# Linear attention and two MLPs on one core: other places for state terms, joins and remainders on VectorE, and the fourth pair's rows in 4 transfers

## The edit

The fifth item's state sum and remainder, the third and fourth joins, ScalarE's rounding of the fifth item's output and of the fifth weight piece, and each chunk's last remainder get other places in their engine's order. The rows of the fourth pair move in 4 transfers of 48 rows in the place of 12 of 16 rows; row 3p + t goes to spare partition p of tile t, where before it was row 16t + p, and the rows of the first MLP's weights are laid out on the host to match.

```diff
-MOVES = 4 * KT
+MOVES = 4
...
                     for h in range(2):
-                        lo = HS * h + DH
-                        for t in range(KT):
-                            src = y3[HS * h + TAIL * t:HS * h + TAIL * (t + 1), :]
-                            sp.dma_start(x[lo:lo + TAIL, t, x_cols(chunk)].bitcast(F32), src.bitcast(F32)).then_inc(x_moved, 16)
+                        src, lo = y3[HS * h:HS * h + DH, :], HS * h + DH
+                        sp.dma_start(x[lo:lo + TAIL, :, x_cols(chunk)].bitcast(F32), src.bitcast(F32)).then_inc(x_moved, 16)
...
 # ScalarE
             spline_in(2)
+            split_w1(4)
             spline_hi(2)
+            round_y(4)
             invert(5)
-            split_w1(4)
             spline_in(3)
             spline_hi(3)
-            round_y(4)
             gate_steps(6)
...
 # VectorE
             spline_lo(1)
+            spline_join(2)
             scan(5)
-            spline_join(2)
             spline_lo(2)
+            states(4)
             newton(5)
             scale_queries(5)
+            rest_y(4)
             spline_join(3)
-            rest_y(4)
-            states(4)
             spline_lo(3)
             for n in range(WINDOW, N1):
                 i, stage = window_of(n)
                 if stage == 3:
-                    rest_y(i)
+                    if i % GROUPS != LAST:
+                        rest_y(i)
                     states(i)
...
                 if stage == 2:
+                    if i % GROUPS == LAST:
+                        rest_y(i)
                     newton(i + 1)
                     scale_queries(i + 1)
...
 # host
-                pieces.append(w_in[(6 + h) * DH + TAIL * t:(6 + h) * DH + TAIL * (t + 1)])
+                pieces.append(w_in[(6 + h) * DH + t:(7 + h) * DH:KT])
```

More of the change, by code:

```diff
@@ L1331, in heads_order, with load @@
         def heads_order(chunk):
-            def load(lo, t, first, count):
+            def load(lo, t, rows, count):
                 for b in range(BATCH):
                     tokens = slice(b * SEQ + chunk * CK, b * SEQ + (chunk + 1) * CK)
-                    sp.dma_start(self.x[lo:lo + count, t, b * CK:(b + 1) * CK], xT[first:first + count, tokens]).then_inc(self.x_loaded, 16)
+                    sp.dma_start(self.x[lo:lo + count, t, b * CK:(b + 1) * CK], xT[rows, tokens]).then_inc(self.x_loaded, 16)
             for t in range(KT):
                 for h in range(2):
-                    load(HS * h, t, (2 * t + h) * DH, DH)
-                    load(HS * h + DH, t, (2 * KT + h) * DH + TAIL * t, TAIL)
+                    own, last = (2 * t + h) * DH, (2 * KT + h) * DH
+                    load(HS * h, t, slice(own, own + DH), DH)
+                    load(HS * h + DH, t, slice(last + t, last + DH, KT), TAIL)
         def plain_order(k):
```

## The program it belongs to

```python
def _attn_ref(q, k, v, f_logit):            # 4 x 8 heads, 768 tokens, 48 wide
    f = 1.0 / (1.0 + np.exp(-f_logit))
    for t in range(S):
        state = f[:, :, t, :, None] * state + np.einsum('bhd,bhe->bhde', k[:, :, t], v[:, :, t])
        y[:, :, t] = np.einsum('bhd,bhde->bhe', q[:, :, t], state)
    return y

x = attn_out.transpose(0, 2, 1, 3).reshape(3072, 384)
h = x @ w_in                                 # first MLP: 384 -> 2048 -> 384
g = np.where(h >= 1, h, np.where(h <= -1, 0.0, (h + 1) ** 2 / 4))
x = g @ w_out
h = x @ w_in2                                # second MLP, same sizes
g = (a0 + a1*h + a2*h**2 + a3*h**3) / (1 + |b0| * |h| + |b1| * h**2 + 1e-6)
out = g @ w_out2
```

## Baseline

| | before |
|---|---|
| median of 3 runs | 920.63 us |
| profiled execution, own time | 919.6 us |
| profiled execution, span | 917.9 us |
| TensorE (PE) busy | 888.4 us, 97% |
| VectorE (DVE) busy | 663.6 us, 72% |
| ScalarE (ACT) busy | 632.2 us, 69% |
| GpSimd (POOL) busy | 276.8 us, 30% |
| granted TensorE clock, 50 to 62 us | 0.72 |
| granted TensorE clock, 62 to 100 us | 1.00 |

### Its profile

One profiled execution on the slowest core, in us unless ns is written; L12 is line 12 of the kernel. 1 busy time (PEld: TensorE's weight loads), 2 busy tenths in 40 slices (PEclk: granted clock), 3 DMA queues, 4 the chain that ended last, 5 costly groups with the idle time before them and its releaser, 6 DMA issues.

```text
span 917.9 us, 13209 instructions
## 1 busy us (share of the span) xinstructions
PE 888.4 (97%) x4786; PEld 733.2 (80%) x4786; DVE 663.6 (72%) x813; ACT 632.2 (69%) x821; POOL 276.8 (30%) x202
## 2 busy tenths in 40 slices
PE   4889999999999999999999999999999999999997
PEld 3668878888888888888887887888888888888885
DVE  8866666655655566555344799999889889899884
ACT  5656665566555655654577788888787887887872
POOL 4434510000010000000055385634344244353233
PEclk9989999999999999999999999999999999999999
DMA  7643113112211311110234121001001001000001
GB/s 208 170 115 120 44 35 103 46 35 64 58 35 36 86 50 52 59 40 1 69 104 126 50 66 35 1 35 35 0 34 34 23 11 34 34 0 0 34 0 39
DMA packets 27513, 48.72 MB, mean 53 GB/s; under 512 B 5312, under 2 KB 8384, under 8 KB 27456
## 3 DMA queue, kind: packets, MB, share of 16 engines
q1 hardware_dynamic: 27456, 48.00, 17.3%
HBM read 36.18 MB, written 9.44 MB: 50 GB/s over the span
## 4 chain that ended last, share of the span: by engine, by line
PE 82%; DVE 8%; ACT 4%; issue 4%; POOL 1%; POOLq 0%; DMA 0%; DVEq 0%; SPq 0%; ACTq 0%
PE acc L1143 19%; PE acc L1187 18%; PE h_pair L1126 18%; PE at_pair L1165 10%; PE h_pair L1165 10%; PE at_pair L1066 3%; PE at_pair L1085 2%; DVE growth L846 2%; PE at_pair L1080 2%; DVE g L917 1%; POOL g_lo L546 1%; PE at_bank L1050 1%; DVE probs L885 1%; ACT t L649 1%; ACT t L646 1%
## 5 line engine op out<-in xcount | busy, mean ns | idle before, releaser
L546 POOL TENSOR_TENSOR g_lo<-g,g_hi 128x1024 fp32r<-128x1024 f32 x48 | 116.8, 2434 | 217.1 <-DVE t L946 212.6
L917 DVE SCALAR_TENSOR_TENSOR g<-h_pair,t 128x512 f32<-128x512 f32 x96 | 66.4, 691 | 140.7 <-ACT t L649 140.5
L646 ACT ACTIVATE t<-h_pair,half 128x512 f32<-128x512 f32 x96 | 66.0, 688 | 104.8 <-PE h_pair L1126 103.6
L1126 PE MATMUL h_pair<-x_hi,w_hi 128*128 128x512 f32 x288 | 113.0, 392 | 3.1 <-DVE x_lo L910 2.3
L511 POOL TENSOR_TENSOR k_s<-k_in,growth 128x512 f32<-128x512 f32 x22 | 29.0, 1318 | 287.3 <-DVE growth L846 271.3
L1187 PE MATMUL acc<-g_hi,w_hi 128*128 128x512 f32 x288 | 112.4, 390 | 1.8 <-POOL g_lo L546 1.8
L1126 PE MATMUL h_pair<-x_hi,w_lo 128*128 128x512 f32 x288 | 112.2, 389 | 0.0
L1126 PE MATMUL h_pair<-x_lo,w_hi 128*128 128x512 f32 x288 | 112.1, 389 | 0.0
L1187 PE MATMUL acc<-g_lo,w_hi 128*128 128x512 f32 x288 | 112.1, 389 | 0.0
L1187 PE MATMUL acc<-g_hi,w_lo 128*128 128x512 f32 x288 | 112.0, 389 | 0.0
L1143 PE MATMUL acc<-g_hi,w_hi 128*128 128x512 f32 x264 | 108.0, 409 | 0.0
(11 more groups left out here) (142 smaller groups left out, 2038.7 us busy)
## 6 DMA issues: line engine op xcount, KB each, us to landing
w_raw<-w SPq DMA_DIRECT2D x32, 384.0 KB, 3.9
f_in<-fC SPq DMA_DIRECT2D x48, 96.0 KB, 2.8
k_in<-kC SPq DMA_DIRECT2D x48, 96.0 KB, 2.5
q_in<-qC SPq DMA_DIRECT2D x48, 96.0 KB, 2.2
mlp_out<-o_sb SPq DMA_DIRECT2D x18, 256.0 KB, 2.9
x_raw<-mlp_out SPq DMA_DIRECT2D x6, 768.0 KB, 4.5
outT<-o_sb SPq DMA_DIRECT2D x18, 256.0 KB, 2.0
v_in<-vC SPq DMA_DIRECT2D x22, 192.0 KB, 2.5
```

The costliest lines, as they stand in the source:

```text
L546: nc.gpsimd.tensor_tensor(g2_lo[r][:, :, :], g2[r][:, :, :], g2_hi[r][:, :, :].bitcast(F32), ALU.subtract).then_inc(lo2_ready, 1)
L646: nc.scalar.activation(t1[n % 2][:, :], h1[n % 2], ACT.Relu, scale=0.5, bias=half[:, :]).then_inc(relu1_ready, 1)
L917: nc.vector.scalar_tensor_tensor(out=g1[n % 2][:, :], in0=h1[n % 2], scalar=1.0, in1=t1[n % 2][:, :], op0=ALU.max, op1=ALU.min).then_inc(g ...
L1126: mm = nc.tensor.matmul(h1[n % 2], w[:, at:at + P], x[:, kt, cols], start=(kt == 0 and j == 0), stop=(kt == KT - 1 and j == 2))
```

## Forecast, written ahead of the run

TensorE, busy 97% of the span, was taken as the bound. Gains of 5.7 us (3.5 + 2.8 - 0.6) and 1.7 us summed to 7.4: 920.6 - 7.4 = 913.2 us, range 910.5 to 918.0.

## Measured

About level: a run takes 0.38% less time than it did.

The changed kernel takes 916.7 us (median of 5 runs, 915.78 to 917.12) against 920.54 us for the kernel before (5 runs, 918.63 to 921.02): ratio 0.9962, 95% interval 0.9951 to 0.9974, so 3.8 us less by the medians; the interval stands for 2.4 to 4.5 us. The fastest executions of the two kernels, 915.78 and 918.46 us over all runs here, are 2.7 us apart. The forecast was 913.2 us, 7.4 us less. The profiled execution took 915.96 us with a span of 914.2 us, where the kernel before had 917.9.

The account below looks back on a forecast made before the run.

Parts of the forecast that it names:

- The wait of 3.5 us for the fifth item's state sum goes, and the low clock behind it: At TensorE's transposes, from about 53.0 to 56.51 us: moving the sum before newton(5) saves 3.5 us plus 2.8 at low clock.
- The clock's part: TensorE work behind the 3.5 us wait: score and second-product matmuls lose 2.3 us, four transposes about 0.5 us more.
- A new wait of about 0.6 us before the sixth item's scores: scores(5) waits for the remainder, now behind the sixth item's queries: about 54.0 us against 53.5 for TensorE; 0.6 us left.
- The sum: Over the whole kernel: 5.7 us around the fifth item and 1.7 us at the last remainder make 7.4 us.
- Each chunk's last remainder, moved forward, is worth 1.7 us of its 2.0 us wait: At the second block's start: the remainder moves ahead of some 2 us of newton and queries, gaining 1.7 us.
- The 4 transfers are worth nothing: On SyncE: the transfers only free its queue and already come early enough, so they were given no gain.
- The way to the other side: ScalarE's fifth weight-piece rounding awaits its load, delays the sixth item's queries several us; TensorE waits before scores(5): 921.8 us.

## Looking back

### Why the forecast was right in direction and about twice too large

The forecast was 7.4 us less; 3.8 us less were measured. **The main cause of the shortfall: a second chain, over ScalarE and VectorE, stood right behind TensorE's wait.** It is the run of scan, join, weight rounding, relu and square, queries, remainder and state sum that each attention item needs while TensorE works on four tiles of the first MLP (a window). In the windows behind the fifth item it takes 22.0 us, where TensorE alone needs 20.6. TensorE came 5.3 us ahead at 58 us and gave 1.6 and 1.2 us of it back at 76 and 98 us, waiting for state sums that the chain had not reached.

The start of that chain shows it best. The join of the fifth tile (tile 4), on VectorE, in the kernel before and in the kernel after (start us, us, instruction, idle before and what ended it):

```profile
58.19 0.69 DVE L917 SCALAR_TENSOR_TENSOR g<-h_pair,t 128x512 f32<-128x512 f32 x1 [1.10 <-ACT t L649]
```

```profile
58.59 0.69 DVE L915 SCALAR_TENSOR_TENSOR g<-h_pair,t 128x512 f32<-128x512 f32 x1 [2.48 <-ACT t L647]
```

While TensorE was 3.6 to 5.3 us ahead around it, this join was 0.4 us later than before. The new order gave TensorE its input sooner and gave the two other engines nothing. Before, the chain paused behind this point, as ScalarE waited for the late TensorE. ScalarE's relu and the join of the sixth tile (tile 5) in the kernel before, then the same join in the kernel after:

```profile
65.10 0.69 ACT L646 ACTIVATE t<-h_pair,half 128x512 f32<-128x512 f32 x1 [4.83 <-PE h_pair L1126]
...
66.48 0.69 DVE L917 SCALAR_TENSOR_TENSOR g<-h_pair,t 128x512 f32<-128x512 f32 x1 [2.23 <-ACT t L649]
```

```profile
64.06 0.69 DVE L915 SCALAR_TENSOR_TENSOR g<-h_pair,t 128x512 f32<-128x512 f32 x1
```

After, the join comes straight behind the scan, 2.4 us earlier. From here the joins of each window's second tile follow each other every 22.0 us in both kernels (88.46 and 110.46 us before, 86.07 and 108.06 after). So these 2.4 us were all that the new order could win, and they are the lead that is left at 98 us. The moved remainder added 1.2 us; together that is 3.6 us at 124 us, and 3.7 us in the two profiled spans.

Point by point:

- *The wait of 3.5 us for the fifth item's state sum goes, and the low clock behind it.* Right. The transposes began 3.6 us earlier, the score matmuls took 1.16 for 2.01 us. The clock's part was put at 2.8 us and was 2.5: the nine second-product matmuls behind the scores take 2.3 us at full clock, not the 2.04 they were compared with.
- *A new wait of about 0.6 us before the sixth item's scores.* Right, 0.76 us. With it the gain there was put at 5.7 us, and TensorE was 5.3 us ahead.
- *The sum: the gains of 5.7 us at 56 us and 1.7 us at 120 us are added and carried to the end.* This is the step that failed. Of the first, 5.3 us at 58 us, only 2.4 us reached the end. It took the list of TensorE's waits for the whole of what can hold TensorE. That list holds only what bound before; a chain that is slower than TensorE over the next 60 us and has less slack than the gain doesn't appear in it. The new order around the fifth item alone brought 1.9 us by the medians, with waits of 1.7 and 1.25 us for the next state sums in its trace.
- *Each chunk's last remainder, moved forward, is worth 1.7 us of its 2.0 us wait.* Too large. The wait went, but behind the block's first tile TensorE now stood 0.7 us for the state sum of the same item, which had stayed where it was. 2.0 less 0.7 is 1.3 us; alone, this part brought 1.0 us.
- *The 4 transfers are worth nothing.* Right, alone 920.88 against 920.62 us.
- *The way to the other side: the fifth weight piece's rounding waits for its load and holds the queries back.* It didn't happen. The rounding ran at 44.89 us, straight behind the work before it on ScalarE. The 921.8 us given for it don't follow from its words either: 920.6 and one more us are 921.6.

That the chain is the cause, and not a side of the change itself, is shown by taking work out of it. With ScalarE's relu and square of each window's first tile moved in front of the rounding of the tile before and the gate steps, the waits for state sums fell from 3.5 to 0.8 us and the kernel to 912.9 us. With GpSimd kept still during VectorE's scan, which shortens it from 2.95 to 1.60 us, they fell to 0.9 us and the kernel to 913.45 us. Both together brought 4.4 us, where 3.8 and 3.2 us were won by each alone. The first of them alone gets to within 0.3 us of the 913.2 us that were forecast.

The signs were in the trace before the change. Its chain that ended last leaves TensorE at 83.6 us and runs over ScalarE and VectorE until the wait at the second block:

```profile
81.32 2.30 PE acc L1143 x9
83.61 0.79 DVE probs L885 x2
...
85.47 2.89 DVE growth L846 x4
```

From 84 us on the end was thus already set by the two other engines and no longer by TensorE, and TensorE waited 0.2 us for a state sum at 100 us. The joins of each window's second tile, 22.0 us apart from 66.48 us on, say the same; from one set of transposes to the next, 79.63 to 100.54 us, TensorE took 20.9 us with that wait in it. The question to ask there was how much of a lead of 5 us this chain would leave.

### What to carry to other kernels

A wait that is removed is worth the smaller of its own length and the slack of the next chain; read how long the other engines take for one period beside the bound engine's own period, before adding gains up. When an engine becomes early, look at whether the engines that feed it became early too: here one did not, and a step moved on ScalarE brought as much as the change itself. Look for operations that last longer than elsewhere in the same trace, such as this scan, and see what runs beside them.

### What the runs showed of the hardware

VectorE slows beside GpSimd. A scan of four 128x128 parts took 1.60 us with GpSimd still and 2.95 us beside its subtraction of weights; two of the three operations for the sixth item's queries took 1.1 us beside it and 0.7 us without. The Trainium skill's page "SBUF — State Buffer", section "Who interferes with whom", says that a VectorE instruction with two SBUF inputs contends with a GpSimd instruction that reads SBUF, and that the port pair they share is an exclusive lock. The scan reads both its inputs from SBUF. The trace agrees that they contend; the four scan instructions together took 1.35 us longer, about half of GpSimd's 2.54 us. How the two took turns isn't shown.

The TensorE clock was low in some executions of the same kind of work and not in others, long before the change acts. The window from 24 to 32 us (columns: window, its length, busy us of PE, PEld, DVE, ACT and POOL, granted clock, DMA share, GB/s), in the kernel before and in the kernel with only the 4 transfers:

```profile
24.00:32.00 8.00, 6.00 (x103) 4.97 (x100) 7.56 (x13) 5.39 (x10) 4.21 (x6) 1.00 0.28 66
```

```profile
24.00:32.00 8.00, 7.11 (x67) 6.31 (x67) 6.31 (x11) 3.57 (x6) 4.40 (x6) 0.59 0.66 188
```

A clock of 0.59 means that most of this window ran at 1.2 GHz. The first tile began about 2.0 us later, 34.61 for 32.56 us. The changed kernel with ScalarE's relu and square early had 0.60 there in its profiled execution, which took 915.17 us, while its five other executions took 912.8 to 913.0 us. The changed kernel itself had a clock of 1.00 there in both of its profiled executions. What decides it stays open.

Over a whole execution the time goes with the clock within one and the same kernel. Of 28 executions of the kernel before, the five at 918.5 to 918.7 us had a mean granted clock of 0.997, the seven at 919.5 to 919.9 us 0.995 or 0.996, and those above 920.7 us 0.992 to 0.994. Of eleven of the changed kernel, five at 915.8 to 916.0 us had 0.999 or 1.000, five at 916.7 to 917.1 us 0.997, and one at 918.0 us 0.994. So a difference under 2 us between two single executions says little here, and so do medians of few of them. The account by the starts of the same work, taken from traces, is the surer one.
